# An attention, gated projection and feed-forward kernel with its first batch in tiles of 256 rows

### Which function is being tuned?

```python
def _attn_ref(q, k, v, mem_k, mem_v):          # B, H, S, D = 4, 8, 768, 64; 8 memory rows
    for c in range(nc):                        # chunks of 32 rows
        q_c = q[:, :, c_start:c_end]
        k_ctx = k[:, :, l_start:r_end]         # 16 rows to the left, 8 to the right
        v_ctx = v[:, :, l_start:r_end]
        k_full = np.concatenate([mem_k, k_ctx], axis=2)
        v_full = np.concatenate([mem_v, v_ctx], axis=2)
        scores = scale * np.matmul(q_c, k_full.transpose(0, 1, 3, 2))
        scores = scores - np.max(scores, axis=-1, keepdims=True)
        a = np.exp(scores)
        a = a / (np.sum(a, axis=-1, keepdims=True) + 1e-09)
        out[:, :, c_start:c_end] = np.matmul(a, v_full)

def _moe_ref(x, w_val, conv_w, w_out):         # 512 wide, 5 taps down the rows
    for k in range(K):
        gate_pre += conv_w[k][None, None, :] * xp[:, k:k + S, :]
    gate = 1.0 / (1.0 + np.exp(-gate_pre))
    val = x @ w_val
    return (gate * val @ w_out)

def _moe2_ref(x, g_ln, w_ch1, w_ch2):          # 512 -> 2048 -> 512
    xn = (x - mu) / np.sqrt(var + 1e-06) * g_ln
    ch = np.maximum(xn @ w_ch1, 0.0) @ w_ch2
    return (x + ch)
```

### What does the change do?

The first batch is worked in three tiles of 256 rows (two units each), the other three batches in tiles of 384 rows as before, so there are nine tiles. The opening takes two units instead of three through attention, and the third set of buffers that unit 2 had goes away. All four value products of the first tile now have a bank of their own. The tables of steps follow the width of the tile, the first-layer weight pieces are spread over more steps, and loads, splits and copies of the opening stand in a new order.

```diff
@@ -15,23 +15,28 @@
...
-TILE = 384
-NT = B * S // TILE
 KB = DM // P
 NB = HID // P
-SUB = TILE // P
...
+SUBS = [2, 2, 2, 3, 3, 3, 3, 3, 3]
+NT = len(SUBS)
+SUB = max(SUBS)
+TILE = SUB * P
+FROM = [sum(SUBS[:t]) for t in range(NT + 1)]
+BATCH = S // P
+START = SUBS[0]
 CPU = P // CHUNK
-UNITS = NT * SUB
+UNITS = FROM[NT]
...
-FIRST = SUB + 1
...
+FIRST = START + 1
...
+def tile_of(U):
+    n = max(t for t in range(NT) if FROM[t] <= U)
+    return n, U - FROM[n]
+
...
+def wide(n):
+    return SUBS[n] * P
...
 def pv_at(t):
-    b = SUB * (t + 1)
-    return {1: 3, 3: 4, 6: 5, 11: 6} if t == 0 else {0: b + 1, 3: b + 2, 10: b + 3}
+    b = FROM[t + 1]
+    if t == 0:
+        return {2: b, 4: b + 1, 10: b + 2}
+    if SUBS[t + 1:t + 2] == [2]:
+        return {0: b + 1, 10: b + 2}
+    return {0: b + 1, 4 if SUBS[t] == 2 else 3: b + 2, 10: b + 3}
...
 def qk_at(t):
-    b = SUB * (t + 1)
-    return {0: 4, 3: 5, 6: 6, 11: 7} if t == 0 else {0: b + 2, 3: b + 3, 10: b + 4}
+    return {0: START + 1, 4: START + 2, 10: START + 3} if t == 0 else {s: U + 1 for s, U in pv_at(t).items()}
...
 def transposes_at(t):
-    b = SUB * (t + 1)
+    b = FROM[t + 1]
     both = (0, 1)
-    return {1: (4, both), 4: (5, both), 10: (6, both), 13: (7, (0,)), 14: (7, (1,))} if t == 0 else {
-        1: (b + 2, both), 8: (b + 3, (0,)), 9: (b + 3, (1,)), 13: (b + 4, (0,)), 14: (b + 4, (1,))}
+    if t == 0:
+        return {2: (b + 1, (0,)), 3: (b + 1, (1,)), 8: (b + 2, (0,)), 9: (b + 2, (1,)), 13: (b + 3, (0,)), 14: (b + 3, (1,))}
+    if SUBS[t + 1:t + 2] == [2]:
+        return {8: (b + 2, (0,)), 9: (b + 2, (1,)), 13: (b + 3, (0,)), 14: (b + 3, (1,))}
+    first = {2: (b + 2, (0,)), 3: (b + 2, (1,))} if SUBS[t] == 2 else {1: (b + 2, both)}
+    return first | {8: (b + 3, (0,)), 9: (b + 3, (1,)), 13: (b + 4, (0,)), 14: (b + 4, (1,))}
...
+def taps_at(t):
+    return 2 if SUBS[t:t + 2] == [2, 2] and t > 0 else 4 if SUBS[t] == 2 else 3
...
 def conv_at(t):
-    return {6 + j: j for j in range(KB)} if t == 0 else {4 + j: j for j in range(KB)}
...
-def taps_at(t):
-    return 6 if t == 0 else 3
+    first = 3 if SUBS[t:t + 2] == [2, 2] and t > 0 else 4
+    return {first + j: j for j in range(KB)}
...
 def val_at(t):
-    return {7 + j: j for j in range(KB)} if t == 0 else {6 + j: j for j in range(KB)}
+    return {s + 2: j for s, j in conv_at(t).items()}
...
 def project_at(t):
-    return {12 + s: s for s in range(SUB)} if t == 0 else {11 + s: s for s in range(SUB)}
+    return {11 + s: s for s in range(SUBS[t + 1])} if t + 1 < NT else {}
...
-W1_AT = {0: 2, 2: 2, 3: 2, 5: 2, 8: 1, 9: 1, 10: 1, 11: 1}
+W1_AT = {0: 2, 1: 1, 2: 1, 3: 1, 5: 1, 6: 1, 7: 1, 8: 1, 9: 1, 10: 1, 11: 1}
...
         def val_bank(n, j):
-            return scores[:, j - 1, 0:TILE] if n == 0 and j in (1, 2) else m1[:, 0:TILE]
+            if n == 0:
+                return [scores[:, 0, 0:wide(0)], scores[:, 1, 0:wide(0)], m1[:, 0:wide(0)], acc[2][:, 0:wide(0)]][j]
+            return m1[:, 0:wide(n)]
...
             load_qk(0)
             load_qk(1)
-            load_qk(2)
             sp.dma_start(ident[:], ident_in).then_inc(ident_here, 16)
             load_v(0)
-            load_piece(0)
             load_v(1)
-            load_piece(1)
+            for n in range(KB):
+                load_piece(n)
             sp.dma_start(conv[:], conv_t).then_inc(conv_here, 16)
             sp.dma_start(g_ln[:], g_t).then_inc(gain_here, 16)
-            load_piece(2)
-            load_piece(3)
-            load_v(2)
             for n in range(KB, 2 * KB):
                 load_piece(n)
+            load_qk(2)
             load_qk(3)
             for n in range(2 * KB, EARLY - 1):
                 load_piece(n)
+            load_v(2)
             load_v(3)
-            load_qk(4)
             load_piece(EARLY - 1)
-            load_v(4)
-            load_w2_raw(2)
-            load_w2_raw(3)
+            for J in range(RING):
+                load_w2_raw(J)
             for n in range(EARLY, EARLY + SUB):
                 load_piece(n)
-            load_w2_raw(0)
-            load_w2_raw(1)
-            load_qk(5)
+            load_qk(4)
...
-                pe.wait_ge(h_done, 1)
-                val(0, KB - 1)
...
                     cols = slice(j * P, (j + 1) * P)
-                    last = three(z[:, j % 2, 0:TILE], [w[:, k, cols] for w in w1], (xt_hi[:, k, :], xt_lo[:, k, :]),
-                                 k == 0, k == KB - 1)
+                    last = three(z[:, j % 2, 0:wide(t)], [w[:, k, cols] for w in w1],
+                                 (xt_hi[:, k, 0:wide(t)], xt_lo[:, k, 0:wide(t)]), k == 0, k == KB - 1)
                 last.then_inc(ch1_done, 1)
...
-                for s in range(SUB):
+                for s in range(SUBS[t]):
...
             qk(0)
             qk(1)
-            qk(2)
-            for U in range(SUB):
+            for U in range(START):
                 transpose_first(U)
+            for U in range(START):
                 pv_first(U)
             val_first()
-            for s in range(SUB):
-                project_part(s, 0)
-            for s in range(SUB):
-                project_part(s, 1)
-            qk(3)
-            for s in range(SUB):
+            for k in range(2):
+                for s in range(START):
+                    project_part(s, k)
+            qk(2)
+            for s in range(START):
                 project_part(s, 2)
+            for s in range(START):
                 project_part(s, 3)
-            for s in range(SUB):
+            for s in range(START):
                 transpose_xn(0, s)
...
-                    if t == 0 and s == 0:
-                        transpose_first(3)
+                    if t == 0 and s == 1:
+                        transpose_first(START)
                 down(t, NB - 1)
...
             exps(0)
             exps(1)
             split_hi(0)
-            exps(2)
+            split_hi(1)
             first_t_to_sbuf(0)
-            split_hi(1)
-            round_x(0)
             split_hi(2)
             first_t_to_sbuf(1)
             split_hi(3)
-            first_t_to_sbuf(2)
+            round_x(0)
+            split_hi(4)
+            split_hi(5)
             round_x(1)
-            round_x(2)
             first_tap(0, 0)
             first_tap(0, 1)
-            split_hi(4)
-            split_hi(5)
+            split_hi(6)
+            split_hi(7)
             gate_sigmoid(0, 0)
             first_tap(0, 2)
-            split_hi(6)
             gate_sigmoid(0, 1)
+            first_tap(0, 3)
             round_h(0, 0)
-            first_tap(0, 3)
-            split_hi(7)
+            split_hi(8)
+            round_h(0, 1)
             gate_sigmoid(0, 2)
-            round_h(0, 1)
-            split_hi(8)
+            split_hi(9)
+            round_h(0, 2)
             gate_sigmoid(0, 3)
-            round_h(0, 2)
+            split_hi(10)
             round_h(0, 3)
-            for n in range(9, EARLY):
-                split_hi(n)
-            exps(3)
-            for s in range(SUB):
+            split_hi(11)
+            for s in range(START):
                 round_xt(0, s)
-            for s in range(SUB):
+            for s in range(START):
                 y_to_sbuf(0, s)
+            exps(START)
...
                 dve.tensor_tensor(y[t % 2][:, s, :], y[t % 2][:, s, :], acc[s][:, :], ALU.add).then_inc(acc_free, 1)
 
             halo(0)
             maxes(0)
             maxes(1)
             inverses(0)
-            maxes(2)
             inverses(1)
-            inverses(2)
+            split_lo(2)
             x_to_sbuf(0)
-            split_lo(2)
+            split_lo(3)
             x_to_sbuf(1)
-            split_lo(3)
-            x_to_sbuf(2)
-            x_lo_part(2)
             convolve(0, 0)
             convolve(0, 1)
             apply_gate(0, 0)
             convolve(0, 2)
             apply_gate(0, 1)
             convolve(0, 3)
+            apply_gate(0, 2)
+            apply_gate(0, 3)
             halo(1)
-            apply_gate(0, 2)
             split_lo(8)
-            apply_gate(0, 3)
-            for n in range(9, EARLY):
-                split_lo(n)
-            maxes(3)
+            split_lo(9)
             moments(0, 0)
             moments(0, 1)
             normalize(0, 0)
-            moments(0, 2)
+            split_lo(10)
             normalize(0, 1)
-            normalize(0, 2)
-            inverses(3)
-            for s in range(SUB):
+            split_lo(11)
+            for s in range(START):
                 xt_lo_part(0, s)
+            maxes(START)
             w1_next = EARLY
...
             scale_probs(0)
+            scale_probs(1)
             split_lo(0)
-            scale_probs(1)
-            scale_probs(2)
             split_lo(1)
             x_lo_part(0)
+            split_lo(4)
             x_lo_part(1)
-            split_lo(4)
-            split_lo(5)
-            h_lo_part(0, 0)
-            split_lo(6)
```

(114 more changed lines are left out.)

120 lines of the change are left out of this document (55 added, 65 removed).

### Where does the old version spend its time?

How to read it: one execution, slowest core, us unless ns; L and a number is a source line. 1 busy time by engine, 2 the same in 40 slices (tenths; PEclk the granted TensorE clock), 3 DMA queues, 4 the chain that set the end, 5 groups by cost and what they waited for, 6 DMA issues and landing times.

```text
span 768.9 us, 14056 instructions
## 1 busy us (share of the span) xinstructions
PE 743.4 (97%) x5904; PEld 665.1 (87%) x5904; DVE 397.4 (52%) x796; ACT 210.8 (27%) x380; POOL 134.0 (17%) x130
## 2 busy tenths in 40 slices
PE   3879999999999999999999999999999999999998
PEld 3859887789988899888988889888998899889897
DVE  4777875566435564366544664356643655123112
ACT  3554533223121323123221232212322223111110
POOL 3424433211110111101120111201111011110000
PEclk9999999999999999999999999999999999999999
DMA  9536954375243442345324552426523433225341
GB/s 326 172 104 200 342 162 161 110 234 165 83 138 115 174 157 89 112 151 196 107 82 151 177 180 83 137 90 200 165 83 103 136 103 105 83 83 165 123 136 69
DMA packets 37870, 110.56 MB, mean 144 GB/s; under 512 B 4528, under 2 KB 4656, under 8 KB 37808
## 3 DMA queue, kind: packets, MB, share of 16 engines
q1 hardware_dynamic: 37808, 109.67, 43.4%
HBM read 94.97 MB, written 14.68 MB: 143 GB/s over the span
## 4 chain that ended last, share of the span: by engine, by line
PE 90%; DVE 6%; issue 1%; ACT 1%; DMA 1%; SPq 0%; POOL 0%; ACTq 0%; DVEq 0%; POOLq 0%
PE acc L418 12%; PE z L418 12%; PE z L420 11%; PE z L419 11%; PE acc L420 11%; PE acc L419 11%; PE m L420 5%; PE m L418 5%; PE m L419 5%; PE m L478 3%; PE scores L434 2%; DVE w_lo L795 1%; DVE gate_xn L885 1%; DMA k<-in_k_t 1%; PE scores L551 1%
## 5 line engine op out<-in xcount | busy, mean ns | idle before, releaser
L919 DVE SCALAR_TENSOR_TENSOR hid_lo<-z,hid_hi 128x384 fp32r<-128x384 f32 x128 | 71.3, 557 | 273.1 <-ACT hid_hi L713 272.8
L418 PE MATMUL z<-xt_hi,w_hi 128*128 128x384 f32 x512 | 173.8, 340 | 2.5 <-DVE xt_lo L914 2.1
L420 PE MATMUL z<-xt_hi,w_lo 128*128 128x384 f32 x512 | 172.7, 337 | 0.0
L419 PE MATMUL z<-xt_lo,w_hi 128*128 128x384 f32 x512 | 172.5, 337 | 0.0
L713 ACT ACTIVATE hid_hi<-z 128x384 fp32r<-128x384 f32 x128 | 62.8, 491 | 358.4 <-PE z L420 358.3
L418 PE MATMUL acc<-w,hid_hi 128*128 128x512 f32 x384 | 154.4, 402 | 0.0
L420 PE MATMUL acc<-w,hid_lo 128*128 128x512 f32 x384 | 152.2, 396 | 0.0
L419 PE MATMUL acc<-w,hid_hi 128*128 128x512 f32 x384 | 151.9, 396 | 0.0
L418 PEld LDWEIGHTS z<-xt_hi,w_hi 128*128 128x128 f32 x512 | 96.4, 188 | 9.2 <-DVE xt_lo L914 2.4
L419 PEld LDWEIGHTS z<-xt_lo,w_hi 128*128 128x128 f32 x512 | 96.4, 188 | 5.3
L420 PEld LDWEIGHTS z<-xt_hi,w_lo 128*128 128x128 f32 x512 | 96.5, 189 | 0.0
(11 more groups left out here) (126 smaller groups left out, 805.2 us busy)
## 6 DMA issues: line engine op xcount, KB each, us to landing
w<-w_kept SPq DMA_DIRECT2D x112, 512.0 KB, 3.3
k<-in_k_t SPq DMA_DIRECT2D x23, 384.0 KB, 5.7
w_kept<-w SPq DMA_DIRECT2D x16, 512.0 KB, 5.2
v<-in_v_w SPq DMA_DIRECT2D x20, 384.0 KB, 5.0
out_y<-y SPq DMA_DIRECT2D x24, 256.0 KB, 4.4
q<-in_q_t SPq DMA_DIRECT2D x23, 256.0 KB, 5.1
stage<-in_w SPq DMA_DIRECT2D x18, 256.0 KB, 4.4
y<-in_w SPq DMA_DIRECT2D x14, 256.0 KB, 4.1
```

The lines of the kernel that those rows point to most:

```text
L418: pe.matmul(dst, sh, mh, start=first, stop=False)
L419: pe.matmul(dst, sh, ml, start=False, stop=False)
L420: return pe.matmul(dst, sl, mh, start=False, stop=last)
L919: dve.scalar_tensor_tensor(hid_lo[j % 2][:], z[:, j % 2, 0:TILE], 0.0, hid_hi[j % 2][:].bitcast(F32), ALU.max, ALU.subtract).then_inc(hidl ...
```

### What were the times without the change?

| | |
|---|---|
| time, median of 3 runs | 769.66 us (768.2 to 770.69) |
| time of the profiled execution | 770.67 us |
| its span in the profile | 768.9 us |
| TensorE busy, share of the span | 743.4 us, 97% |
| TensorE weight loads busy | 665.1 us, 87% |
| VectorE, ScalarE, GpSimd busy | 397.4, 210.8, 134.0 us |
| weight load of 128x128, mean | 188 ns |
| share of TensorE in the chain that ended last | 90% |
| TensorE busy in 0 to 20, 20 to 40, 40 to 60 us | 8.25, 17.80, 15.03 us |
| TensorE busy in 100 to 120, 120 to 140, 140 to 160 us | 18.92, 19.62, 18.15 us |
| TensorE busy in 160 to 680 us | 520.0 us |

### Faster or slower?

Slower: a run takes 0.88% more time than it did.

The changed kernel takes 776.55 us (median; 775.64 to 777.74) against 770.06 us (the median of four executions of the kernel before; it was 769.66 us of the first three): 0.9% slower, ratio 1.0088 with a 95% interval of 1.0068 to 1.0108. Its profiled execution took 775.64 us, with a span of 773.9 us, 5.0 us over that of before; the medians lie 6.5 us apart.

What follows compares the result with a forecast made beforehand. TensorE is without gaps from about 160 us, so only added matmul time counts there; ahead of that, 12 - 8 - 2.5 = 1.5 us gained gives 768.2 us, 8 in 10 between 760 and 777.

Steps and rivals of the forecast that it cites:

- the allowance for the first tile: First tile: splitting and storing the same weights in about 62 us of matmuls costs 1.5 us, DMA already 0.98 busy.
- The opening: Chain ahead of the feed-forward: third unit's attention, taps and normalisation go out, 12 us gained; feed-forward starts near 41 us.
- The work moved into the busy part: Busy part of TensorE: projections for 128 rows 5.4 us, one more attention unit 1.9 us, transposes 0.7 us; 8 us back.
- Narrow tiles: Up-projections of 256 columns at about 0.117 us: three small tiles cost the same as two large; 1 us for ninth boundary.
- The strongest case against: Weight load of 188 ns not hidden behind 256 columns: 720 matmuls at 0.130 us add 9 us, giving 777 us.

### Why was the prediction wrong?

The forecast was a gain of 1.5 us, to 768.2 us, with a range that ended at 777 us and 0.40 for slower. The time rose by 6.5 us to 776.55 us, just inside the range, on the other side.

**Main cause.** In the first tile the kernel still has to load twelve pieces of the first-layer weights, copy each on ScalarE and subtract on VectorE, in the same in-order lists as the attention and the convolution of the next tile, now behind a shorter tile. TensorE then waited 8.6 us in the first tile instead of 3.3 us, 3.7 us of it in one wait for the first gate, behind which it ran 3.4 us at half clock. With the pieces taken out of both kernels, the first tile of the changed one fell by 7.6 us and that of the one before by 2.6 us, and the times came to 767.65 and 767.15 us: a difference of 6.5 us had become one of 0.5 us. Of these 6.0 us the first tile gives 4.9 us; 1.15 us is a larger lead of the opening, whose end lay between 39.4 and 40.7 us in the profiled executions of the changed kernel's variants.

Two things meet there that no run took apart. A step of the loop has 2.8 us of matmuls with 256 rows where it had 4.2 us with 384, and the new tables also bring the next tile's convolution forward, from step 6 to 4, and its first value product from step 7 to 6. So that product was due 32.5 us after the start of the tile and came 3.7 us late, where before it ran 38.4 us after the start. A run with the old steps in the narrow tile would tell how much of the wait is the tables' doing. GpSimd has a part in it too: four taps of 256 columns ahead of that gate took 3.6 us beside two of its instructions and the next four 2.0 us, and the twelve splits took 13.9 us in all where they had taken 10.9 us, since eight of them instead of four took over 1.2 us, each beside a GpSimd instruction.

**The step that failed** is the allowance for the first tile: "1.5 us for the first tile: it must split and store the same weights in about 62 us of matmuls". It saw the collision and priced it too low, and by DMA instead of VectorE. Measured, the first tile lost 5.3 us more to idle time than before and 1.1 us more to the low clock, 6.4 us. The trace of before held the warning. VectorE was already busy for 16.7 of 20 us between 80 and 100 us, in the very steps that were to become a third shorter. From 91.70 to 123.03 us the chain that ended last ran through ScalarE and VectorE, without a single matmul, these splits and taps among it. Two of its lines:

```profile
100.02 1.35 DVE w_lo L795
101.38 0.54 DVE gate_xn L885
```

The forecast's reason was that DMA was 0.98 busy. But of the 8.6 us that TensorE waited after the change, 7.5 us were for VectorE's gates and transposes, and ScalarE waited for the load of a weight piece only 1.3 us in the whole tile, all before 47 us. With the convolution on 32 columns, the second-layer weights whole and the first-layer pieces gone, the tile waited only 1.9 us, so the larger stream, second-layer weights through DMA and GpSimd, cost at most that there.

**The opening** was forecast to give 12 us, with the feed-forward starting near 41 us. It gave 12.35 us and started at 40.70 us. The sum was right; its parts (the third unit's attention, taps, normalisation) were not measured apart, and neither was the new order of the opening's loads and copies, which the gain contains.

**The work moved into the busy part** was put at 8 us: projections for 128 rows, one unit of attention, its transposes. No run measured it alone. With the weight pieces out of both kernels, the opening's lead was 52.86 - 39.36 = 13.50 us, and the loops of the first batch gave back 12.73 us (203.19 against 190.46 us). Of that, 3.2 us are idle time that differs there in the first and third tile, 1.8 us the price of narrow tiles, and 1.0 us goes the other way, since the changed kernel then ran less of its first tile at half clock (3.3 us against 5.4 us); about 8.7 us are left for the moved work. Worked out that way the 8 us were near enough, but this is a remainder, not a measurement.

**Narrow tiles** were priced at 1 us for one more boundary and nothing for the matmuls. Three narrow steps take 3 x 2.81 = 8.43 us where two wide ones take 2 x 4.17 = 8.34 us. With the second batch in narrow tiles too, where no weight is split and there is no opening, the time rose by 1.8 us in the trace and 1.9 us in the medians. The strongest case against, that weight loads of 188 ns would not hide and a matmul of 256 columns would take 0.130 us, did not come about: they start 0.118 us apart. That the time landed near that case's 777 us, and inside the range, was luck. On such pairs the Trainium skill ("TensorE: Matmul & The Clock Gate", section "Back-to-back issue gap") says that the spacing is set by the weight load and the matmul together. No part of the load shows here: at 256, 384 and 512 columns the spacing is 0.118, 0.173 and 0.233 us, 0.45 to 0.46 ns for each column.

**The sum** closes: 12.35 gained, the 8 of the forecast for moved work, 6.4 in the first tile, 1.8 for narrow tiles and 1.4 for a wait in the third tile, which has three units to prepare in narrow steps, make a loss of 5.3 us. Measured at the end of the first batch it is 5.35 us. With the remainder of 8.7 us in place of the 8 it would be 6.0 us, so it closes to about 0.7 us. The wait in the third tile was not in the forecast; with the second batch in narrow tiles too it moved to the last narrow tile, the only one that prepares a wide one.

What fell on the way: it is neither VectorE's subtractions nor its taps by their size. With the low parts of the pieces computed on 8 of 512 columns the first tile lost only 2.65 us (2.2 us in the kernel before), though these twelve subtractions still took 7.4 of 13.9 us; with the taps on 32 of 256 columns it lost 1.5 us. The pieces count as a chain, ScalarE copy, then subtraction, then whatever stands behind them in VectorE's list. Which other link of the chain weighs most (the ScalarE copy or the wait for it) was not tried apart; the load's arrival can hardly be it, by the 1.3 us above.

### What carries over to other kernels?

Narrowing the first tile shortens the opening, but work of that tile that does not shrink with its rows, such as weight preparation, then has fewer matmuls to hide behind. Price it per step: add up what each in-order list must do between two matmuls of the loop, not over the whole tile, and count a long TensorE wait with the half-clock stretch that may follow it (here 3.7 us, then 3.4 us at 1.2 GHz). To test such a suspicion take the whole work out, loads and predecessors too, in both kernels; instructions made smaller keep their place in the list and much of their time.

### What did the runs show of the hardware?

A VectorE instruction that reads two operands from SBUF, as taps and weight splits do, is held by a GpSimd instruction that it meets, and few columns do not spare it. Four taps of 32 columns took 2.79 us beside a GpSimd product of 1.04 us and a subtraction of 1.29 us, and 1.10 us without; a weight split of 8 columns took 0.22 us alone and 0.75 us beside GpSimd, where it ended with the GpSimd instruction, at 58.1 us. A VectorE instruction with one of its operands in PSUM was not held: the low part of the hidden rows (256 columns) took 0.42 us beside a GpSimd subtraction, at 61.19 us of the changed kernel, and 0.43 us without, at 56.93 us. The Trainium skill ("SBUF — State Buffer", section "SBUF: two separate sides") describes an exclusive lock on a port pair which the two engines share, taken by VectorE instructions with two SBUF inputs against GpSimd instructions that read SBUF, and held for a whole instruction; the traces here agree with that.

TensorE ran 6.8 us at half clock around the start of the first tile in the changed kernel (39.46 to 46.28 us); it had waited 2.3 and 0.7 us just ahead, and the clock fell inside a third wait, of 1.4 us, which ended at the first up-projection. The kernel before ran 3.4 us at half clock there, after a wait of 2.1 us, and 6.8 us with the weight pieces left out (51.48 to 58.29 us). So the first matmuls behind an opening run at 1.2 GHz in either kernel, and how long they do is not settled by the width of the tile.
